# An attention state built per head, with contiguous k, an overlapped first tile and no loop over the dense tiles

## The edit

k is stored in SBUF head by head, as v is, so that one transfer loads four heads of k with runs of 1536 bytes. `k_times_v` multiplies each head alone, 64 weight columns with 64 moving columns, and puts the result on partitions 0 to 63 or 64 to 127 of the bank. The first three calls have banks of their own. Ahead of tile 0, k is issued from the SyncE queue and v from the ScalarE queue, the two state calls come before the transposes of q, the transposes alternate with the output products, ScalarE only squares (VectorE scales out of PSUM), a square root is run once at the start, GpSimd splits the first weight slice, and TensorE runs 18 transposes of the identity before the data are there. All twelve dense tiles are written out as straight code on every engine.

```diff
-        k_rows = area(KN).rearrange("p (j h d) -> p j h d", h=HH, j=KVJ)
+        k_rows = area(KN).rearrange("p (h j d) -> p h j d", h=HH, j=KVJ)
...
+        FIRST_KV = [psH[1], psY, psQ]
...
         def over_tiles(engine, tile):
-            tile(0, 0, before=False)
-            with engine.Fori(0, SUPER - 1) as i:
-                tile(i, 1, kv=True)
-                tile(i, 2, kv=True)
-                tile(i + 1, 0)
-            tile(SUPER - 1, 1)
-            tile(SUPER - 1, 2, ahead=False)
+            for t in range(TILES):
+                i, c = t // 3, t % 3
+                tile(i, c, before=t > 0, ahead=t < TILES - 1, kv=c > 0 and i < SUPER - 1)
...
+        def load_rows(engine, src, b, half, to, signal):
+            engine.dma_start(to[0:KVP, :, :, :].rearrange("p h j d -> p h (j d)"),
+                             src[bass.ds(b, 1), half * HH:(half + 1) * HH, :, :].rearrange(
+                                 "b h (p j) d -> p (b h) (j d)", j=KVJ)).then_inc(signal, 16)
...
-                for h in range(HH):
-                    sp.dma_start(k_to[0:KVP, :, h, :],
-                                 k[bass.ds(b, 1), half * HH + h, :, :].rearrange(
-                                     "b (p j) d -> p (b j) d", j=KVJ)).then_inc(signal, 16)
...
+                load_rows(sp, k, b, half, k_rows, kv_in)
+                load_rows(sp, v, b, half, v_rows, kv_in)
...
+            load_rows(sp, k, 0, 0, k_rows, kv_in)
+            load_rows(sp, k, 0, 1, k_first, kv_in_1)
             load_q(0, 0, first=True)
...
# GpSimd
+            pool.wait_ge(stage_in[0], 32)
+            nc.gpsimd.tensor_copy(w_in_0[:, 0, :, :], st0[:, 0, :, :])
+            nc.gpsimd.tensor_copy(w_out_0[:, 0, :, :], st0[:, 1, :, :]).then_inc(dense_hi_0, 1)
+            pool.wait_ge(dense_hi_0, 1)
+            nc.gpsimd.tensor_tensor(w_in_0[:, 1, :, :], st0[:, 0, :, :], w_in_0[:, 0, :, :].bitcast(F32), ALU.subtract)
+            nc.gpsimd.tensor_tensor(w_out_0[:, 1, :, :], st0[:, 1, :, :], w_out_0[:, 0, :, :].bitcast(F32),
+                                    ALU.subtract).then_inc(dense_split_0, 1)
...
# ScalarE
+                if is_first(a):
+                    nc.scalar.activation(o_sb[:, j, :], FIRST_O[j][:, :], ACT.Square).then_inc(o_set, 1)
+                    return
...
+            load_rows(act, v, 0, 0, v_rows, kv_in)
+            load_rows(act, v, 0, 1, v_first, kv_in_1)
...
+            nc.scalar.activation(rms[:, 1, :, :], meta[:, :, 0:H], ACT.Sqrt)
...
# VectorE: dense_low(0) left out
-                V.tensor_tensor(o, o, rms[:, 2, j, :].unsqueeze(2).to_broadcast([P, H, D]), ALU.mult
+                raw = FIRST_O[j][:, :].rearrange("p (h d) -> p h d", h=H) if is_first(a) else o
+                V.tensor_tensor(o, raw, rms[:, 2, j, :].unsqueeze(2).to_broadcast([P, H, D]), ALU.mult
...
# TensorE
+                bank = FIRST_KV[n] if isinstance(n, int) and n < 3 else psO
                 for c in range(2):
-                    for j in range(KVJ):
-                        mm = pe.matmul(psO[:, c * P:(c + 1) * P],
-                                       kr[0:KVP, j, 2 * c:2 * c + 2, :].rearrange("p h d -> p (h d)"),
-                                       vr[0:KVP, 2 * c:2 * c + 2, j, :],
-                                       start=(j == 0), stop=(j == KVJ - 1))
+                    for r in range(2):
+                        for j in range(KVJ):
+                            mm = pe.matmul(bank[r * D:(r + 1) * D, c * D:(c + 1) * D], kr[0:KVP, 2 * c + r, j, :],
+                                           vr[0:KVP, 2 * c + r, j, :], start=(j == 0), stop=(j == KVJ - 1),
+                                           tile_position=(0, r * D))
...
+            pe.wait_ge(pool_chain, IDENT_LINK)
+            for _ in range(18):
+                pe.transpose(psO[:, 0:P], ident[:, :], ident[:, :])
             pe.wait_ge(consts, 2)
             k_times_v(0)
-            for j in range(TG):
-                q_transpose(0, 0, j)
             k_times_v(1)
-            for j in range(TG):
-                q_times_kv(0, 0, j, 2)
+            q_transpose(0, 0, 0)
+            q_transpose(0, 0, 1)
+            q_times_kv(0, 0, 0, 2)
+            q_transpose(0, 0, 2)
+            q_times_kv(0, 0, 1, 2)
+            q_times_kv(0, 0, 2, 2)
...
-            pe.wait_ge(o_set, TG)
-            k_times_v(2)
             pe.wait_ge(alpha_T, 2)
             for j in range(TG):
                 x_transpose(0, j)
+            k_times_v(2)
```

More of the change, by code:

```diff
@@ L141, in attention_dense_moe_routed_moe @@
         padmeta = sb("padmeta", [1, META])
-        k_first = AR[:, A2:A2 + KN].rearrange("p (j h d) -> p j h d", h=HH, j=KVJ)
+        k_first = AR[:, A2:A2 + KN].rearrange("p (h j d) -> p h j d", h=HH, j=KVJ)
         v_first = AR[:, A2 + KN:A2 + 2 * KN].rearrange("p (h j d) -> p h j d", h=HH, j=KVJ)
@@ L180, in attention_dense_moe_routed_moe @@
         dense_hi = sem("dense_hi")
+        dense_hi_0 = sem("dense_hi_0")
+        dense_split_0 = sem("dense_split_0")
         dense_split = sem("dense_split")
@@ L249, in attention_dense_moe_routed_moe @@
         block = ctx.enter_context(nc.Block())
+        IDENT_LINK = 5
         def group_place(c, j):
@@ L300, in over_units, with load_kv @@
                 unit(UNITS - 1, (UNITS - 1) % 2, (UNITS - 1) // 2, ahead=False)
+        def load_rows(engine, src, b, half, to, signal):
+            engine.dma_start(to[0:KVP, :, :, :].rearrange("p h j d -> p h (j d)"),
+                             src[bass.ds(b, 1), half * HH:(half + 1) * HH, :, :].rearrange(
+                                 "b h (p j) d -> p (b h) (j d)", j=KVJ)).then_inc(signal, 16)
         @block.sync
         def _(sp):
[L305 to L311, removed]
-                for h in range(HH):
-                    sp.dma_start(k_to[0:KVP, :, h, :],
-                                 k[bass.ds(b, 1), half * HH + h, :, :].rearrange(
-                                     "b (p j) d -> p (b j) d", j=KVJ)).then_inc(signal, 16)
-                sp.dma_start(v_to[0:KVP, :, :, :].rearrange("p h j d -> p h (j d)"),
-                             v[bass.ds(b, 1), half * HH:(half + 1) * HH, :, :].rearrange(
-                                 "b h (p j) d -> p (b h) (j d)", j=KVJ)).then_inc(signal, 16)
+            def load_kv(n, b, half):
+                sp.wait_ge(kv_mm, 1 if isinstance(n, int) and n == 2 else n)
+                load_rows(sp, k, b, half, k_rows, kv_in)
+                load_rows(sp, v, b, half, v_rows, kv_in)
             def load_q(i, c, first=False):
@@ L329, in load_dense @@
             def load_dense(f):
-                if f >= 2:
-                    sp.wait_ge(dense_split, f - 1)
+                if f == 2:
+                    sp.wait_ge(dense_split_0, 1)
+                elif f > 2:
+                    sp.wait_ge(dense_split, f - 2)
                 st = stage1[:, f % 2, :]
@@ L346, in store_meta @@
                              meta[:, :, :]).then_inc(meta_saved, 16)
-            load_kv(0, 0, 0, into=(k_rows, v_rows))
-            sp.wait_ge(consts, 1)
-            sp.dma_start(lists.rearrange("(p n) o -> p (n o)", p=P), pad).then_inc(lists_init, 16)
+            load_rows(sp, k, 0, 0, k_rows, kv_in)
+            load_rows(sp, k, 0, 1, k_first, kv_in_1)
             load_q(0, 0, first=True)
-            load_kv(1, 0, 1, into=(k_first, v_first))
             load_dense(0)
@@ L486, in _ @@
                                          base=0, pattern=[[-1, P]], channel_multiplier=1))
+            assert links[0] == IDENT_LINK
             link(nc.gpsimd.memset(upper[:, :], 0.0))
@@ L501, in _ @@
                            allow_small_or_imprecise_dtypes=True).then_inc(consts, 1)
+            st0 = stage1[:, 0, :].rearrange("p (t c n) -> p t c n", t=2, c=CH)
+            w_in_0, w_out_0 = w_in_v[:, :, :, 0:P], w_out_v[:, :, 0, :].rearrange("p h (c n) -> p h c n", c=CH)
+            pool.wait_ge(stage_in[0], 32)
[5 more added lines that the diff above has]
+                                    ALU.subtract).then_inc(dense_split_0, 1)
             pool.wait_ge(lists_init, 16)
@@ L513, in put_in_lists @@
                     pool.sem_inc(pool_passed, 1)
-            with pool.Fori(0, TILES - 1) as t:
+            for t in range(TILES - 1):
                 put_in_lists(t)
@@ L569, in kv_evacuate @@
                         kvbd[r * D:(r + 1) * D, bl, 2 * half:2 * half + 2, r * D:(r + 1) * D],
-                        psO[r * D:(r + 1) * D, 0:2 * P].rearrange("p (c n) -> p c n", c=2)[:, :, r * D:(r + 1) * D],
+                        bank[r * D:(r + 1) * D, 0:2 * D].rearrange("p (c n) -> p c n", c=2),
                         ACT.Copy)
@@ L585, in o_evacuate @@
                     act.wait_ge(x_tr, 3 * a)
[L586 to L590, removed]
+                if is_first(a):
+                    nc.scalar.activation(o_sb[:, j, :], FIRST_O[j][:, :], ACT.Square).then_inc(o_set, 1)
+                    return
```

(49 more changed lines are left out.)

## The program it belongs to

```python
# q, k, v: (8 batches, 8 heads, 576 rows, 64)
kv  = einsum('bhsd,bhse->bhde', k, v)        # one 64x64 state per head
o   = einsum('bhsd,bhde->bhse', q, kv)
x   = o / sqrt(mean(o*o, -1) + 1e-6) * g_norm  # -> (4608 tokens, 512)
h   = x @ w_in                                # 512 -> 2048
g   = maximum(h, 0) + alpha * minimum(h, 0)
x   = g @ w_out                               # 2048 -> 512
# routed: each token goes to the expert with the largest logit
e   = argmax(x @ w_gate);  gate = softmax(x @ w_gate)[e]
out = gate * sigmoid(x @ w_output_gate) * (maximum(x @ w1[e], 0) @ w2[e])   # 512 -> 1024 -> 512
```

## Where the time went without the edit

| what | value |
|---|---|
| median of 3 runs | 1527.7 us |
| the profiled execution, its own time | 1532.9 us |
| the profiled execution, its span | 1531.1 us |
| TensorE busy | 1493.1 us, 98% of the span |
| TensorE's weight loads busy | 1319.0 us, 86% |
| VectorE busy | 718.1 us, 47% |
| ScalarE busy | 503.4 us, 33% |
| GpSimd busy | 123.9 us, 8% |
| mean granted clock of TensorE | 0.989 |
| transferred | 104.69 MB in 132023 packets, 92928 of them under 512 B |

### Its profile

The page is one execution under the profiler, slowest core; times in us unless marked ns, Lnnn a source line. Parts: engine busy times, 40 slices in busy tenths (PEclk is TensorE's granted clock), DMA queues, the critical chain, the costliest instruction groups (busy, mean ns, idle before and its releaser), DMA issues.

```text
span 1531.1 us, 28178 instructions
## 1 busy us (share of the span) xinstructions
PE 1493.1 (98%) x8061; PEld 1319.0 (86%) x8062; DVE 718.1 (47%) x1781; ACT 503.4 (33%) x1003; POOL 123.9 (8%) x139
## 2 busy tenths in 40 slices
PE   5999999999999999999999999998999999999997
PEld 5989999998999998999999999977888888888886
DVE  2685555564545454555556564664123114444411
ACT  3443232323232322223232322234233224444422
POOL 0000000000000000000000000111111111111111
PEclk8999999999999999999999999999999999999999
DMA  9332121102112101212110000444114114444410
GB/s 190 104 118 73 33 73 33 42 2 75 33 49 56 36 8 30 53 26 73 32 42 2 21 2 21 98 127 145 50 48 140 42 42 146 152 147 148 149 48 31
DMA packets 132023, 104.69 MB, mean 68 GB/s; under 512 B 92928, under 2 KB 107408, under 8 KB 131922
## 3 DMA queue, kind: packets, MB, share of 16 engines
q1 hardware_dynamic: 124050, 82.32, 19.3%
q0 software_dynamic: 7872, 21.09, 4.4%
HBM read 84.04 MB, written 20.65 MB: 68 GB/s over the span
## 4 chain that ended last, share of the span: by engine, by line
PE 93%; DMA 2%; DVE 1%; ACT 1%; SPq 1%; issue 1%; POOL 0%; POOLq 0%; ACTq 0%
PE psH L1262 26%; PE psAcc L1274 25%; PE psAcc L1386 14%; PE psH L1365 14%; PE psO L1192 3%; PE psO L1219 2%; PE psO L1375 2%; PE psY L1243 2%; PE psQ L1346 1%; PE psQ L1205 1%; PE psY L1237 1%; PE psY L1229 1%; DMA AR<-rows,uid 1%; DMA lists<-meta,slot 1%; DMA AR<-in_v_dram 0%
## 5 line engine op out<-in xcount | busy, mean ns | idle before, releaser
L1262 PE MATMUL psH<-XG,W 128*128 (+1 forms) x2304 | 441.8, 340 | 6.6 <-issue 4.0
L1274 PE MATMUL psAcc<-W,XG 128*128 128x512 f32 x1728 | 437.4, 398 | 0.0
L1262 PEld LDWEIGHTS psH<-XG,W 128*128 128x128 f32 x2304 | 413.4, 190 | 22.5 <-issue 5.0
L1274 PEld LDWEIGHTS psAcc<-W,XG 128*128 128x128 f32 x1728 | 314.3, 188 | 58.5 <-DVE XG L941 0.2
L652 ACT ACTIVATE XG<-AR 128x128 fp32r<-128x128 f32 (+1 forms) x384 | 138.0, 364 | 645.4 <-DVE AR L937 640.1
L934 DVE TENSOR_SCALAR AR<-psH,acol 128x384 f32<-128x384 f32 x192 | 118.6, 618 | 325.0 <-PE psH L1262 322.6
L1365 PE MATMUL psH<-W,XG 128*128 (+1 forms) x996 | 250.4, 400 | 1.1 <-DVE W L914 1.1
L1386 PE MATMUL psAcc<-W,XG 128*128 (+1 forms) x984 | 244.1, 397 | 0.0
L1386 PEld LDWEIGHTS psAcc<-W,XG 128*128 128x128 f32 x984 | 183.4, 190 | 37.5
L1365 PEld LDWEIGHTS psH<-W,XG 128*128 128x128 f32 x996 | 180.9, 188 | 38.4 <-DVE W L914 1.5
L1098 DVE TENSOR_TENSOR XG<-psO,XG 128x512 fp32r<-128x512 f32 x82 | 56.6, 691 | 217.8 <-ACT XG L710 214.5
(11 more groups left out here) (175 smaller groups left out, 906.3 us busy)
## 6 DMA issues: line engine op xcount, KB each, us to landing
AR<-in_moe_w_dram SPq DMA_DIRECT2D x68, 512.0 KB, 5.5
AR<-in_k_dram SPq DMA_DIRECT2D x64, 144.0 KB, 3.2
AR<-in_v_dram SPq DMA_DIRECT2D x16, 576.0 KB, 5.4
rows<-AR SPq DMA_DIRECT2D x36, 256.0 KB, 2.1
AR<-in_q_dram SPq DMA_DIRECT2D x32, 256.0 KB, 3.1
AR<-in_moe_w_in_dram SPq DMA_DIRECT2D x16, 256.0 KB, 2.9
AR<-in_moe_w_out_dram SPq DMA_DIRECT2D x16, 256.0 KB, 3.1
AR<-in_q_dram SPq DMA_DIRECT2D x8, 128.0 KB, 3.2
```

Of the source, the lines that this page charges most:

```text
L1262: mm = pe.matmul(psH[f % 2][:, 0:TILE], w_in_v[:, wp, cc, f * P:(f + 1) * P], xT[:, b, xp, cc, :], start=(cc == 0 and (wp, xp) == PARTS[0] ...
L1274: mm = pe.matmul(psAcc[m][:, :], gT[:, f % 2, gp, m * P:(m + 1) * P], w_out_v[:, wp, f, :], start=(f == 0 and (gp, wp) == PARTS[0]), stop= ...
```

## Forecast, written ahead of the run

The prediction took TensorE, busy for 98% of the span, as the bound. From 1527.7 us it took 10 for the lead-in and 4 for the loop and added 9 for the state product: about 1523 us, between 1512 and 1535.

## On the chip

About level: a run takes 0.47% less time than it did.

| kernel | median, us | runs | range, us | to the kernel before |
|---|---|---|---|---|
| before | 1529.27 | 6 | 1527.04 to 1533.81 | |
| after | 1523.36 | 6 | 1518.89 to 1524.66 | 0.9953, 95% interval 0.9938 to 0.9969 |

What follows compares the result with a forecast made beforehand.

Steps and rivals of the forecast that it cites:

- the lead-in: Before the first tile: earlier k and v, an early square root and work taken off the chain save 10 us.
- the loop edges: Dense tile loop: TensorE stands still twice, 4.0 us in sum; straight code removes both, 4 us less.
- the state product: Product of k and v: 48 passes at 70 ns, 0.65 us more a call over 14 calls, 9 us more.
- the sum up to the first dense matmul: Before the first tile: k and v land about 7 us earlier, other savings bring 10 us less.

## Afterwards

### Why the prediction came out right, though each of its three terms was wrong in size

The prediction said 1523 us, as 10 us less in the lead-in (the time before the first tile can start), 4 us less at the loop edges and 9 us more in the state product. Measured were 1523.4 us. What the runs show is about nothing in the lead-in, 7 us less at the loop and nothing in the state product. The sum came out because the two large errors cancel, and that is luck.

**The main cause is the loop, and it is worth more than was said.** The forecast took 4.0 us, the idle time of TensorE that the table of waits names for the two jumps back of the loop over the dense tiles. In the trace the stretches from one tile to the next that hold such a jump took 80.9 and 81.3 us before and 77.4 after, 7.4 us in sum. Half of that is the standstill, 1.86 and 2.15 us. Most of the rest is what comes behind: after the first jump the next twelve passes took 3.91 us instead of 2.27, at a granted clock of 0.52. So the mechanism was right as far as the standstill, and the step that failed is to price a jump by its wait alone. The runs settle it: the kernel before with its loop written out, and nothing else changed, took 1522.5 us against 1529.0 (ratio 0.9951, the whole change 0.9953), and the changed kernel with the loop put back took 1531.7 against 1529.0 (ratio 1.0014). It is TensorE's own jump: with straight code on TensorE alone and loops on all other engines the kernel before took 1523.3 us against 1531.3. The Trainium skill, "Runtime: NRT & Kernel Launch", section "Instruction fetch mechanics", says that a taken branch whose target lies outside the two pages of instructions held breaks the sequential prefetch, so that the engine waits for the fetch of the target. The traces agree as far as they go, with 1.9 to 2.3 us of standstill at each of eight jumps in four profiled executions and none where the loop only ends. They don't show the fetch itself.

**The lead-in gained 10 us in the forecast and nothing in the end.** Two steps failed. The first is the sum up to the first dense matmul (`hidden`): it started 4.7 us sooner, at 33.02 us, not 10. The second half of k and v landed 5.1 us sooner (7 were expected), at 13.31 us. From that landing to the first `hidden` it took 19.7 us, against 19.2 before, though no function table is loaded in this chain any more, which cost 1.28 us before. The forecast left out what the new order puts into the chain: TensorE stood idle for 3.85 us until the norm was done, its granted clock was 0.50 from 26 to 32 us, and the third state product, which used to run in idle time, took 3.5 us between the transposes of x and the first `hidden`. In the variant that loads and multiplies the third pair of k and v earlier, the first `hidden` started at 30.50 us.

The second failed step is the unsaid one, that a sooner start of the first dense matmul is a sooner end. The first `output` of tile 0 waits for more: the attention work for tile 1 stands ahead of it on TensorE and needs the whole state of batch 1, whose second half is the fourth state product, and that shares the buffers of k and v with the third. The timelines of SyncE's queue show when that last pair is asked for; first the kernel before, then the kernel after:

```profile
32.58 2.62 SPq L313 DMA_DIRECT2D AR<-in_k_dram  x4
35.25 0.63 SPq L316 DMA_DIRECT2D AR<-in_v_dram  x1
```

```profile
33.12 0.34 SPq L306 DMA_DIRECT2D AR<-in_k_dram  x1
33.51 0.92 SPq L306 DMA_DIRECT2D AR<-in_v_dram  x1
34.47 0.48 SPq L332 DMA_DIRECT2D AR<-in_moe_w_in_dram  x1
```

k is asked for no sooner than before and v 1.7 us sooner, although all work ahead is 4 to 5 us sooner, as the change put the third product behind the transposes of x. TensorE then waited 2.1 us for v and 2.5 us for the copied state, and the third weight slice, queued behind that pair, landed at 42.6 us. The chain of waits of the kernel after runs through this slice: ScalarE copies the state only behind its work on it. The windows (us, busy time and count of PE, PEld, DVE, ACT, POOL, then granted clock, DMA share, GB/s), before and after, show the rest:

```profile
33.00:53.00 20.00, 16.36 (x90) 15.17 (x91) 12.49 (x25) 10.34 (x22) 0.00 (x0) 0.83 0.52 138
50.00:52.00 2.00, 2.00 (x12) 1.66 (x11) 0.56 (x1) 1.76 (x4) 0.00 (x0) 1.00 0.00 0
```

```profile
33.00:53.00 20.00, 14.93 (x101) 13.26 (x100) 8.20 (x17) 7.97 (x18) 0.00 (x0) 0.74 0.53 138
50.00:52.00 2.00, 2.00 (x6) 1.58 (x5) 1.47 (x3) 0.99 (x3) 0.00 (x0) 0.50 0.00 0
```

TensorE is less busy there than before, and behind its waits the first `output` ran at a granted clock of 0.50: its nine passes took 3.92 us, against 2.31 at full clock before. So 1.0 us ahead at its start became 0.6 us behind at its end. With the third pair of k and v loaded ahead of the first weight slice and multiplied ahead of the transposes of x, the kernel took 1516.9 us against 1529.0 (ratio 0.9921, the change as it stands 0.9953), and tile 1 started 3.7 us sooner: part of the time in the lead-in was there to be had, and was lost to this order.

**The state product cost nothing instead of 9 us.** The forecast put a pass with 64 weight columns at 70 ns, between the 56 ns that columns alone would give and the 80 ns seen in another product with 64 weight columns but 128 moving columns. It took 50 ns: 48 passes in 2.40 us, against 24 in 2.69. The `output` behind a call took 0.2 us longer, and a stretch with two calls stayed at 81.8 us. The forecast also counted 14 calls in the steady part, where there are 12, so that its own 70 ns would give about 8 us. With the new form alone the kernel took 1530.6 us against 1531.3, ratio 0.9994 (0.9980 to 1.0008). The failing step is the transfer of a time from a shape that had the weight columns right and the moving columns twice as long. The Trainium skill, "TensorE: Matmul & The Clock Gate", section "LDWEIGHTS (loading the stationary operand)", puts a load's time in proportion to its columns. These two passes agree: 112 ns with 128 weight columns, 50 ns with 64. The 80 ns of the other product, also with 64 weight columns, don't follow from that alone.

**Open.** The changed kernel with its loop put back was 0.8 to 3.7 us slower than the kernel before, and only 1.8 us of waiting for gathered rows was found for it. It ran at a mean granted clock of 0.986 to 0.991, the kernel before at 0.991 to 0.995, but no run separates this cause. Nor is it shown why the clock fell behind some jumps only. In the lead-in the second product of the changed kernel took 4.28 us for its 48 passes while the profile gives a full granted clock, and that isn't explained either.

### What to carry to other kernels

A jump back costs more than the wait that bears its name: compare a stretch that holds it with the same stretch without it, since TensorE may run at half clock afterwards. Where the loop body is long and TensorE is the bound, write out TensorE's loop first. A lead-in that ends sooner is worth only what the next scarce thing lets through, so follow the chain on to the first place where both traces run at the same steady pace, and look there. When each term of a sum comes from rows, a right total still says little about the terms: check them one by one.

### What the runs showed of the hardware

- A jump back cost TensorE 1.9 to 2.3 us of standstill every time (1.86, 2.15, 2.24, 2.25, 1.99, 2.04, 2.27, 1.98 us), but the half clock behind it came only at some of them: the twelve passes then took 2.35 to 2.37 us four times, and 3.27 to 3.91 us the other four. So the same loop costs 4.4 us in one execution and 7.4 in another. The end of the loop, where no jump is taken, cost nothing (77.31 against 77.42 us).
- A float32 pass with 96 rows, 64 weight columns and 64 moving columns comes every 50 ns; with 128 and 128 every 112 ns, both at full clock. In the lead-in, where the granted clock was 0.50 for the first 2.4 us of them, 48 of the short passes took 3.5 us instead of 2.5. Twice as many passes, each with half the columns on both sides, took 0.3 us less in a call.
- Behind such a run of short passes the next `output` took 2.28 us instead of 2.08. Why isn't shown.
- While four transfers of 576 KB, two on SyncE's queue and two on ScalarE's, were under way, SyncE needed 11.6 us for three issues of q, against 4.4 us before, and the third pair of k and v was asked for at 18.45 us, against 17.07. That the large transfers held up the issues is the likely reason, but no run takes it apart.
